# A linear-attention state update moved ahead of the next chunk's scores, with the state in two buffers

**Profile.** How to read it: one execution, slowest core, us unless ns; L and a number is a source line. 1 busy time by engine, 2 the same in 40 slices (tenths; PEclk the granted TensorE clock), 3 DMA queues, 4 the chain that set the end, 5 groups by cost and what they waited for, 6 DMA issues and landing times.

```text
span 760.7 us, 10427 instructions
## 1 busy us (share of the span) xinstructions
PE 755.2 (99%) x3838; PEld 624.0 (82%) x3838; DVE 499.3 (66%) x726; ACT 250.9 (33%) x387; POOL 487.6 (64%) x523
## 2 busy tenths in 40 slices
PE   9999999999999999999999999999999999999998
PEld 7888888888888888888888888888888878888887
DVE  7327887686566566666665675666679995646564
ACT  7312333423223223132232232231234444333310
POOL 8815879488577586586685775865473266858521
PEclk9999999999999999999999999999999999999999
DMA  9988110001201001120010030011000100001004
GB/s 331 335 272 284 56 57 28 28 29 56 69 28 57 28 28 31 56 66 29 28 55 29 29 97 28 28 30 52 31 28 1 56 28 28 30 27 56 1 0 166
DMA packets 26593, 51.32 MB, mean 67 GB/s; under 512 B 3112, under 2 KB 9008, under 8 KB 26544
## 3 DMA queue, kind: packets, MB, share of 16 engines
q1 hardware_dynamic: 26384, 50.64, 20.1%
q10 hardware_dynamic: 160, 0.02, 0.0%
HBM read 45.38 MB, written 5.28 MB: 67 GB/s over the span
## 4 chain that ended last, share of the span: by engine, by line
PE 96%; DVE 2%; issue 1%; ACT 0%; ACTq 0%
PE banks L1555 42%; PE banks L1567 36%; PE banks L1594 7%; PE banks L1457 5%; PE banks L1501 1%; PE banks L1469 1%; PE banks L1491 1%; PE banks L1509 1%; PE banks L1517 0%; DVE hl L966 0%; DVE qs L1016 0%; DVE xf_l L966 0%; PE banks L1434 0%; DVE probs L1006 0%; ACT a_kept L739 0%
## 5 line engine op out<-in xcount | busy, mean ns | idle before, releaser
L617 POOL TENSOR_TENSOR hl<-ring,hh 128x512 fp32r<-128x512 f32 x114 | 150.9, 1334 | 162.6 <-ACT hh L739 162.6
L1197 DVE TENSOR_TENSOR acc<-banks,acc 128x512 f32<-128x512 f32 x215 | 146.9, 689 | 123.9 <-PE banks L1555 122.9
L1567 PE MATMUL banks<-xf_h,wf_h 128*128 128x512 f32 x400 | 156.2, 390 | 0.9 <-ACT a_kept L739 0.6
L1567 PE MATMUL banks<-xf_l,wf_h 128*128 128x512 f32 x400 | 155.6, 389 | 0.0
L1567 PE MATMUL banks<-xf_h,wf_l 128*128 128x512 f32 x400 | 155.6, 389 | 0.0
L739 ACT ACTIVATE hh<-ring 128x512 fp32r<-128x512 f32 x120 | 74.0, 630 | 230.6 <-DVE ring L1177 129.3
L1555 PE MATMUL banks<-hh,d_h 128*128 128x512 f32 x384 | 149.5, 389 | 0.0
L1555 PE MATMUL banks<-hh,d_l 128*128 128x512 f32 x384 | 149.4, 389 | 0.0
L1555 PE MATMUL banks<-hl,d_h 128*128 128x512 f32 x384 | 149.4, 389 | 0.0
L1177 DVE SCALAR_TENSOR_TENSOR ring<-banks,pb 128x512 f32<-128x512 f32 x96 | 65.0, 689 | 48.9 <-PE banks L1567 42.4
L617 POOL TENSOR_TENSOR wf_l<-wf_s,wf_h 128x1280 fp32r<-128x1280 f32 (+1 forms) x40 | 87.8, 2216 | 3.8 <-ACT wf_h L739 3.8
(11 more groups left out here) (149 smaller groups left out, 1073.2 us busy)
## 6 DMA issues: line engine op xcount, KB each, us to landing
d_s<-in_moe_w SPq DMA_DIRECT2D x16, 512.0 KB, 3.3
up_raw<-in_moe_w SPq DMA_DIRECT2D x14, 512.0 KB, 3.3
w_raw<-in_w3T SPq DMA_DIRECT2D x16, 256.0 KB, 6.7
up_raw<-in_w SPq DMA_DIRECT2D x8, 512.0 KB, 3.2
pb<-route_scratch SPq DMA_DIRECT2D x12, 256.0 KB, 4.8
out<-acc SPq DMA_DIRECT2D x11, 256.0 KB, 2.0
wo_raw<-in_w_out SPq DMA_DIRECT2D x8, 256.0 KB, 5.9
chunk_w<-in_kT SPq DMA_DIRECT2D x8, 256.0 KB, 5.5
```

The lines of the kernel that those rows point to most:

```text
L617: return tt(dst, whole, high.bitcast(F32), ALU.subtract)
L1197: tt(cols, group_bank(g), cols, ALU.add).then_inc(acc_done, 1)
L1567: last = mm(bank, x, y, start=start and n == 0 and i == 0, stop=n == len(TERMS[piece]) - 1 and i == 2, skip_group_check=True)
```

**Starting point.**

- time, median of 3 runs: 762.15 us (762.09 to 762.46)
- the profiled execution's own time: 762.53 us
- its span: 760.7 us
- granted TensorE clock over the span: 1.0
- TensorE busy, matmul: 755.2 us (99%)
- VectorE busy: 499.3 us (66%)
- GpSimd busy: 487.6 us (64%)
- ScalarE busy: 250.9 us (33%)
- chain that ended last: TensorE 96%, VectorE 2%

**Computes.**

```python
for b in range(nb):
    qb, kb, vb = (q[:, :, sl], k[:, :, sl], v[:, :, sl])
    intra = np.einsum('bhic,bhjc->bhij', qb, kb) * Dmask[None]      # scores, masked
    intra = np.einsum('bhij,bhjd->bhid', intra, vb)                 # outputs
    inter = np.einsum('bhid,bhde->bhie', qb * lam_pow[None], kv_state)   # from the state
    out[:, :, sl] = intra + inter
    kb_dec = kb * rev_pow[None]
    kv_state = lam_block[None, :, None, None] * kv_state + np.einsum('bhsd,bhse->bhde', kb_dec, vb)  # update
...
for e in range(E):
    h = np.maximum(x @ w1[e], 0.0)
    out += p[:, e:e + 1] * (h @ w2[e])
...
a = x @ w1
b = x @ w2
h = a * b @ w3
return (h @ w_out).astype(np.float32)
```

**Change tried.** On TensorE the update of a chunk comes right after its outputs, ahead of the next scores and of the part from the state. The state has two buffers, read from one and written to the other. VectorE makes the state of the chunk itself, ahead of the next mask, where it made that of the chunk before; it waits until the buffer that it writes has been read, and TensorE's update waits until VectorE has read the update before it from `kv_bank`.

```diff
@@ -235,7 +235,7 @@
         e_at = [d0 + 8 * KB]
         qs = place(e_at, "qs", [P, 2, HP, P])
         k_dec = place(e_at, "k_dec", [P, HP, 2, D])
-        state = place(e_at, "state", [P, HP, D])
+        state = place(e_at, "state", [P, 2, HP, D])
         assert e_at[0] <= work0
         chunk_acc = nc.alloc_sbuf_tensor_at("chunk_acc", [P, KT, T], F32, offset=acc0)
 
@@ -1020,11 +1020,14 @@
                 n = i % NT
                 dve.wait_ge(kv_done, updates(i))
                 new = kv_bank[:, 0:HP * D].rearrange("p (a e) -> p a e", a=HP)
+                if i >= 1:
+                    dve.wait_ge(attended, i)
                 if n == 0:
-                    nc.vector.tensor_copy(state[:, :, :], new).then_inc(state_ready, 1)
+                    nc.vector.tensor_copy(state[:, i % 2, :, :], new).then_inc(state_ready, 1)
                     return
+                dve.wait_ge(state_ready, updates(i - 1))
                 for a in range(HP):
-                    last = nc.vector.scalar_tensor_tensor(out=state[:, a, :], in0=state[:, a, :],
+                    last = nc.vector.scalar_tensor_tensor(out=state[:, i % 2, a, :], in0=state[:, (i - 1) % 2, a, :],
                                                           scalar=q_pow[:, a, P - 1:P], in1=new[:, a, :],
                                                           op0=ALU.mult, op1=ALU.add)
                 last.then_inc(state_ready, 1)
@@ -1033,8 +1036,8 @@
             mask(0)
             for i in range(NCH):
                 n = i % NT
-                if n >= 1:
-                    keep_state(i - 1)
+                if n < NT - 1:
+                    keep_state(i)
                 if i < NCH - 1:
                     mask(i + 1)
                 if n < NT - 1:
@@ -1498,7 +1501,7 @@
                 for h in range(H):
                     p, r = divmod(h, 2)
                     rows = slice(r * D, (r + 1) * D)
-                    last = mm(out_bank(i)[rows, p * P:(p + 1) * P], state[rows, p, :], qs[rows, i % 2, p, :],
+                    last = mm(out_bank(i)[rows, p * P:(p + 1) * P], state[rows, (i - 1) % 2, p, :], qs[rows, i % 2, p, :],
                               start=False, stop=True, skip_group_check=True)
                 return last
 
@@ -1527,14 +1530,16 @@
                 last = outputs(i)
                 if n == 0:
                     last.then_inc(attended, 1)
+                if n < NT - 1:
+                    if i == 0:
+                        pe.wait_ge(fold_left, FG + 3)
+                    else:
+                        pe.wait_ge(state_ready, updates(i - 1))
+                    update(i)
                 if i < NCH - 1:
                     scores(i + 1)
                 if n >= 1:
                     from_state(i).then_inc(attended, 1)
-                if n < NT - 1:
-                    if i == 0:
-                        pe.wait_ge(fold_left, FG + 3)
-                    update(i)
 
             def group(g):
                 Q, at = divmod(g, GR)
```

**Effect.** New time over old: 1.0014, so close to no change.

| | before | after |
|---|---|---|
| time, median of 22 runs | 762.14 us (761.53 to 762.96) | 763.22 us (762.64 to 763.98) |
| ratio after to before | | 1.0014, 95% interval 1.0007 to 1.0020 |
| span of the profiled execution | 760.7 us | 761.1 us |
| granted TensorE clock | 1.0 | 1.0 |

What follows compares the result with a forecast made beforehand. TensorE was taken to bound attention. Two openings at 0.3 us, plus 0.7 us for `k_dec`, less 0.2 us in the last chunk, made 1.1 us more: 763.2 us, range 762.3 to 764.4.

Steps and rivals of the forecast that it cites:

- Nothing much to save: TensorE in attention: only 0.5 us of it waits, always for the state, so the change can save at most that.
- The mask's margin in steady chunks: Eight steady chunks: if the mask's 0.4 us margin failed, some 0.2 us lost in each, about 764.8 us in all.
- Two openings that stall about 0.5 us each for the mask: Opening chunk of each batch: no update covers the mask, a 0.5 us stall less the old 0.15 us state wait.
- The working behind the 0.5 us: Openings: first mask half about 0.55 us ahead of the scores' end, taking half of 1.29 us and a handoff.
- A stall of 0.7 us for `k_dec` in chunk 10: Chunk 10: the update wants `k_dec` 4.5 us after chunk 8 is done, but GpSimd needs 5.2 us; about 0.7 us stall.
- forecast 5.2: GpSimd before chunk 10's update: 2.1 us to ScalarE's split end, about 0.4, 1.50, and 1.06 for `k_dec`, with handoffs.
- The last chunk gains its 0.2 us wait: Last chunk of attention: its old wait goes, counted as 0.2 us off the sum.

Runs made afterwards that it cites:

- 11 later ones: The changed kernel run once more with nothing altered, against the kernel before at 761.80 us: 763.52 us, ratio 1.0019.

**Why the prediction was right.**

It forecast 763.2 us, 1.1 us slower, and 763.22 us was measured (762.14 before). The main cause of the measured outcome is the late `k_dec` of chunk 10: the update moved ahead of the scores wants its decayed keys about 2 us earlier in the chunk, and GpSimd still had a split of chunk 8 to do first, so TensorE stood idle 0.6 us for the keys. Another 0.5 us went to the last scaled queries, which VectorE makes after that update: they met a later split of GpSimd's and took 1.55 us. With only GpSimd's order of `k_dec` and chunk 8's split exchanged both waits were gone, and the changed kernel took 762.05 us where it took 763.52, a ratio of 1.0001 to the kernel before; with only chunk 10 put back into the old order they were gone too, at 762.16 us, a ratio of 1.0003. Attention itself goes the same way in the traces: 40.12 us before, 41.84 with the change, 40.38 and 40.55 with the two edits.

Point by point:

- Nothing much to save, since TensorE waited only 0.5 us in attention: right. The changed order did remove those waits, and steady chunks stayed at 3.60 us.
- The mask's margin in steady chunks, which as the strongest way to slower was to fail: it held. In a steady chunk the mask ended about 2.1 us after the update (62.12 to 64.22 us), as said, and no steady chunk waits for it.
- Two openings that stall about 0.5 us each for the mask, less 0.15 us of an old wait, 0.3 us net each: right in mechanism, and a little too large. The waits are 0.44 us each. With only chunk 10 in the old order, both mask waits are there and the last chunk's old wait is back; attention is then 0.43 us longer than before, which leaves about 0.2 us for each opening. No run took the mask waits alone away. The working behind the 0.5 us does not give it: half of 1.29 us and a handoff, less the 0.55 us by which the mask was to come ahead of the end of the scores, is about 0.24 us with the handoff of 0.14 us below. The chain after shows the mask starting only 0.40 us ahead of that end (51.76 and the 1.09 us that scores take make 52.85 us), and 0.70 + 0.14 - 0.40 is the 0.44 us:

```profile
51.76 0.67 PE banks L1472 x8
...
52.45 0.70 DVE probs L1006
53.15 0.14 issue
53.29 1.17 PE banks L1494 x16
```

- A stall of 0.7 us for `k_dec` in chunk 10: right in mechanism and size. TensorE idled 0.63 us and began the update 5.3 us after it had gone on to chunk 9 (81.26 to 86.58 us), forecast 5.2. Within that sum two terms changed places: GpSimd's larger split took 0.96 us, not 1.50, and `k_dec` 1.51 us, not 1.06. Before, scaled queries of VectorE began just ahead of the split (84.77 against 84.82 us); with the change they began just ahead of `k_dec` (84.83 against 84.89 us), and each time the later of the two was the long one. That the sum held is luck.
- "The last chunk gains its 0.2 us wait": this step failed. It freed the last product from its state but put nothing for its queries, which with the change VectorE makes after the update and state of the chunk ahead, while GpSimd is at its splits. They took 1.55 us where they had taken 0.74 before, and TensorE waited 0.5 us for them. With only GpSimd's order exchanged they took 1.07 us and nothing waited. The lateness of the update is not the reason by itself, since it moves the outputs ahead of that product back by as much as the queries, which began 2.70 us after the update here and 2.65 us after it there. Between the changed kernel and the one with only GpSimd's order exchanged the tail differs by 1.3 us, where the forecast had 0.7; the gain of 0.2 us shows up only with that exchange.

By the traces the terms are 0.43 for the openings, 1.3 for the tail, 0.14 for the very first outputs (1.16 against 1.02 us, in both traces of the changed kernel and in no other) and 0.17 off for the last chunk's old wait: 1.7 us against the forecast's 1.1. The 22 runs give 1.08 us, 11 later ones 1.72 us; their intervals are 0.5 to 1.5 us and 0.8 to 2.1 us (of 762 us). So by the traces and the later runs the forecast of the sum was too low, and that it met the 22 runs almost exactly, with one of its terms of the wrong sign, is in part luck.

**What to carry to other kernels.**

When an instruction moves ahead in one engine's order, go through each of its inputs and ask what its producer has to do first in its own program order; the slack that the old place gave is what the change spends. Then follow the late piece on, and ask which work on the other engines the instructions after it now run beside: behind a stall of 0.6 us, queries that met a split of GpSimd's cost another 0.5 us one chunk later. For differences near 0.1%, measure the stretch that changed in each trace, since here it began at times up to 1.3 us apart from trace to trace.

**What the runs showed of the hardware.**

The scaled queries (VectorE, both inputs in SBUF) take 0.68 us alone and up to 1.58 us when GpSimd is at work, and in the pairs below the one that starts second pays. With the change, the queries that began at 84.83 us took 0.69 us, and the `k_dec` that began 0.06 us after them took 1.54 us instead of 1.06. Where only the first chunk of each batch kept the old order, it was the other way about in the second chunk: `k_dec` began at 53.70 us and took 1.06 us, and the queries that began at 53.73 us took 1.57 us:

```profile
53.70 1.06 POOL L641 TENSOR_TENSOR k_dec<-chunk_acc,decay 128x512 f32<-128x512 f32 x1 [3.58 <-PE banks L1514]
```

The Trainium skill says this in "SBUF — State Buffer", section "Who interferes with whom": a VectorE instruction with two SBUF inputs contends with a GpSimd instruction that reads SBUF, and whichever is issued first blocks the other for its whole length. These traces agree but for about 0.14 us: the queries lost 0.89 us where `k_dec` had 1.03 us left to run, and in the other pair `k_dec` lost 0.48 us where the queries had 0.63 us left.

On TensorE the outputs take 0.88 us on the chain when they follow the update and 1.02 us when they follow the part from the state, and the update 0.47 us after the outputs but 0.62 us after the state's part. The two orders cost the same in sum, 1.49 or 1.50 us.
